# Middle blocks: products joined by accumulation in PSUM, with half down products between them

**Trace summary.** How to read it: one execution, slowest core, us unless ns; L and a number is a source line. 1 busy time by engine, 2 the same in 40 slices (tenths; PEclk the granted TensorE clock), 3 DMA queues, 4 the chain that set the end, 5 groups by cost and what they waited for, 6 DMA issues and landing times.

```text
span 841.7 us, 15092 instructions
## 1 busy us (share of the span) xinstructions
PE 837.3 (99%) x5876; PEld 714.5 (85%) x5876; DVE 551.0 (65%) x1020; ACT 355.6 (42%) x557; POOL 294.0 (35%) x278
## 2 busy tenths in 40 slices
PE   9999999999999999999999999999999999999998
PEld 8788888898889888888888888888888888888886
DVE  5656567666755576555855563667889898898831
ACT  2444343333322243223422233355566676766632
POOL 2687555445332253225221222246431113211000
PEclk9999999999999999999999999999999999999999
DMA  9934358854444435444444304210175544456351
GB/s 341 386 118 143 129 175 307 273 197 150 153 137 127 151 114 165 161 137 127 131 133 142 111 26 150 100 38 13 50 231 172 176 148 151 162 183 182 112 181 57
DMA packets 75592, 129.21 MB, mean 154 GB/s; under 512 B 7552, under 2 KB 25984, under 8 KB 75520
## 3 DMA queue, kind: packets, MB, share of 16 engines
q1 hardware_dynamic: 74944, 127.71, 46.5%
q10 hardware_dynamic: 576, 0.52, 0.2%
HBM read 94.65 MB, written 33.55 MB: 152 GB/s over the span
## 4 chain that ended last, share of the span: by engine, by line
PE 99%; ACT 0%; DVE 0%; issue 0%
PE acc L671 32%; PE h L575 19%; PE o_ps L1482 16%; PE p L1374 14%; PE h L641 10%; PE att L508 2%; PE att L520 2%; PE att L534 1%; PE att L552 1%; PE acc L692 1%; PE att L544 1%; PE acc L520 0%; PE h L658 0%; PE att L500 0%; PE h L500 0%; ACT o L1501 0%
## 5 line engine op out<-in xcount | busy, mean ns | idle before, releaser
L671 PE MATMUL acc<-g_hi,w 128*128 128x512 f32 x768 | 258.8, 398 | 0.0
L1147 POOL TENSOR_TENSOR g_lo<-g_raw,g_hi 128x512 fp32r<-128x512 f32 x96 | 130.6, 1360 | 309.6 <-ACT g_hi L715 309.6
L671 PEld LDWEIGHTS acc<-g_hi,w 128*128 128x128 f32 x768 | 144.1, 188 | 34.6 <-issue 3.4
L785 ACT ACTIVATE g_raw<-g_raw,half_bias 128x512 f32<-128x512 f32 x96 | 69.3, 722 | 230.7 <-DVE g_raw L997 230.7
L1010 DVE TENSOR_TENSOR h<-h 128x256 f32<-128x256 f32 x192 | 81.1, 422 | 106.0 <-PE h L575 76.5
L671 PE MATMUL acc<-g_lo,w 128*128 128x512 f32 x384 | 149.8, 390 | 0.0
L715 ACT ACTIVATE g_hi<-g_raw 128x512 fp32r<-128x512 f32 x96 | 60.7, 633 | 86.8 <-DVE g_raw L1002 86.7
L575 PE MATMUL h<-x_hi,s 128*128 128x256 f32 x512 | 93.8, 281 | 0.0
L997 DVE TENSOR_SCALAR g_raw<-h 128x512 f32<-128x512 f32 x96 | 53.5, 557 | 57.1 <-PE acc L671 55.7
L1002 DVE TENSOR_TENSOR g_raw<-h,g_raw 128x512 f32<-128x512 f32 x96 | 68.6, 714 | 24.0 <-ACT g_raw L785 23.9
L575 PEld LDWEIGHTS h<-x_hi,s 128*128 128x128 f32 x512 | 81.1, 189 | 2.5
(11 more groups left out here) (144 smaller groups left out, 1489.8 us busy)
## 6 DMA issues: line engine op xcount, KB each, us to landing
s<-w_sums SPq DMA_DIRECT2D x128, 256.0 KB, 2.8
z<-zq SPq DMA_DIRECT2D x24, 512.0 KB, 2.8
zt<-z SPq DMA_DIRECT2D x92, 128.0 KB, 3.0
kT<-in_kT SPq DMA_DIRECT2D x24, 256.0 KB, 3.3
q<-in_q SPq DMA_DIRECT2D x24, 256.0 KB, 2.8
v<-in_v SPq DMA_DIRECT2D x24, 256.0 KB, 3.5
w_sums<-s_made SPq DMA_DIRECT2D x6, 1024.0 KB, 5.1
x2T<-y SPq DMA_DIRECT2D x24, 256.0 KB, 2.7
```

What stands on the lines that cost most here:

```text
L671: last = mm(acc[m][:, :], ww, gg[:, f % 2, :], start=f == 0 and t == 0, stop=f == FT1 - 1 and t == 2)
L785: nc.scalar.activation(gate[:, f % 2, :], gate[:, f % 2, :], ACT.Square, bias=half_bias[:, 0:1], scale=0.5).then_inc(sem["squared"], 1)
L1147: tt(g[1][:, f % 2, :], gate[:, f % 2, :], g[0][:, f % 2, :].bitcast(F32), ALU.subtract)\
```

**Timings so far.**

- time, median of 3: 843.97 us (843.2 to 844.18)
- the profiled execution's own time: 843.57 us
- its span: 841.7 us
- TensorE matmul, weight load busy: 837.3 us (99%), 714.5 us (85%)
- VectorE, ScalarE, GpSimd busy: 551.0 us (65%), 355.6 us (42%), 294.0 us (35%)
- granted TensorE clock: 1.00

**Task.**

```python
# q, k, v: (4, 8, 768, 64); retention with a decay per head, then two feed-forward layers
for t in range(S):
    state = gamma * state + einsum('bhd,bhe->bhde', k[:, :, t], v[:, :, t])
    y[:, :, t] = scale * einsum('bhd,bhde->bhe', q[:, :, t], state)
x = y as (3072, 512)                        # tokens x (heads * head_dim)
h = x @ w_in                                # (512, 2048)
g = where(h >= 1, h, where(h <= -1, 0, (h + 1)**2 / 4))
x = g @ w_out                               # (2048, 512)
h = x @ w_in2                               # (512, 1024)
s = h * softmax(h)
out = ((s - mean(s)) / sqrt(var(s) + 1e-6) * g_ln) @ w_out2
```

**Modification.** In the middle blocks P1 opens a chain of accumulation in one PSUM region: ScalarE copies P1 out, P6 is added onto it by TensorE (U2, copied out), then P7 (read by h22's join), then P4, and the whole is copied out as h21. P3 is added in the same way onto P5, which is copied out before. VectorE keeps three joins a pair of seven, ScalarE makes four copies instead of one. The order of the products is 1, 2, 6, 5, 3, 7, 4, and t3's place in the order of x's parts moves. The down products of a pair run in halves: the second half of one from before after P2, and the two halves of the even tile's after P5 and P7; the first half of the odd tile's stands at the end. In the first pair of all the order is another. `g_raw` gets a place of its own, so the clamp waits for the low part made (`g_lo`) and the high copy for the down product (`g_used`). The evacuation in a block's second pair stands behind the high copy on ScalarE and behind h11's join on VectorE.

```diff
 LAST_Q = FPAIRS * len(SEVEN)
-P_ORDER = (1, 2, 7, 6, 5, 3, 4)
+P_ORDER = (1, 2, 6, 5, 3, 7, 4)
+COPIES = ("P1", "U2", "P5", "h21")
+JOINS = ("h11", "h12", "h22")
 S_USER = (7, 6, 5, 3)
 PREPARE_AT = (4, 7, 10)
 AHEAD = len(PREPARE_AT)
...
 
+def copied(q, name):
+
+    return len(COPIES) * q + COPIES.index(name) + 1
+
+
+def joined(q, name):
+
+    return len(JOINS) * q + JOINS.index(name) + 1
+
+
 def pair_number(blk, p):
     return (blk - SEVEN[0]) * FPAIRS + p
 
...
-X_ORDER = (("t3", "b11", "b21", "t2", "t1", "b22", "t4"), ("b11", "b21", "t3", "t2", "t1", "b22", "t4"))
+X_ORDER = (("t3", "b11", "b21", "t2", "t1", "b22", "t4"), ("b11", "b21", "t2", "t1", "b22", "t3", "t4"))
 
 
...
 
-        half_bank = [hb[n // 2][:, n % 2 * HALF:(n % 2 + 1) * HALF] for n in range(4)]
-        P_PLACE = {1: 0, 2: 1, 6: 2, 7: 3, 5: 0, 3: 1, 4: 2}
+        chain = hb[0][:, LEFT_T]
+        P_PLACE = {1: chain, 6: chain, 7: chain, 4: chain, 2: hb[1][:, LEFT_T], 5: hb[1][:, RIGHT_T],
+                   3: hb[1][:, RIGHT_T]}
+        P_OPENS = (1, 2, 5)
 
         def of_product(p):
-            return half_bank[P_PLACE[p]]
+            return P_PLACE[p]
+
+        h11, h12, h21, h22 = h[:, 0, LEFT_T], h[:, 0, RIGHT_T], h[:, 1, LEFT_T], h[:, 1, RIGHT_T]
 
         def gelu_in(blk, f):
             return h[:, f % 2, :] if blk in SEVEN else hb[f % 2][:, :]
...
                         last = mm(of_product(p), weights(ww, k), x_part(block, xx)[:, k, :],
-                                  start=k == 0 and i == 0, stop=k == 1 and i == 2)
+                                  start=p in P_OPENS and k == 0 and i == 0, stop=k == 1 and i == 2,
+                                  skip_group_check=p not in P_OPENS)
                 last.then_inc(sem["products1"], 1)
 
             def pair(blk, p):
@@ -591,43 +608,50 @@
                     pe.wait_ge(sem["s_loaded"][n], 16 * (q + 1))
                     return lambda part_, k: s[0][:, n, part_, k * P:(k + 1) * P]
 
+                f1_before, f0, f1 = (divmod(blk * FT1 + 2 * p - n, FT1) for n in (3, 2, 1))
+
                 if q:
-                    pe.wait_ge(sem["taken1"], 7 * q)
+                    pe.wait_ge(sem["part1"], copied(q - 1, "h21"))
                 else:
                     pe.wait_ge(sem["gmax"], SEVEN[0] * FT1 - 1)
                 have("b11")
                 product(1, block_of(first, 0), "b11")
+                if q:
+                    pe.wait_ge(sem["taken1"], joined(q - 1, "h12"))
+                else:
+                    down(*f0, (0, 1))
+                    pe.wait_ge(sem["gmax"], SEVEN[0] * FT1)
                 have("b21")
                 product(2, block_of(first, 1), "b21")
-
-                if q == 0:
-                    down(*divmod(blk * FT1 + 2 * p - 2, FT1))
-                    pe.wait_ge(sem["gmax"], SEVEN[0] * FT1)
+                if q:
+                    down(*f1_before, (2, 3))
+                pe.wait_ge(sem["part1"], copied(q, "P1"))
+                have("t2")
+                product(6, sums(1), "t2")
+                pe.wait_ge(sem["taken1"], joined(q, "h11"))
+                have("t1")
+                product(5, sums(2), "t1")
+                attention(blk + 1, 4 * p)
+                down(*f0, (0, 1) if q else (2,))
+                attention(blk + 1, 4 * p + 1)
+                pe.wait_ge(sem["part1"], copied(q, "P5"))
+                have("b22")
+                product(3, sums(3), "b22")
                 have("t3")
                 product(7, sums(0), "t3")
-                have("t2")
-                product(6, sums(1), "t2")
-                attention(blk + 1, 4 * p)
-                if q:
-                    down(*divmod(blk * FT1 + 2 * p - 2, FT1))
-                attention(blk + 1, 4 * p + 1)
-                pe.wait_ge(sem["part1"], q + 1)
-                pe.wait_ge(sem["taken1"], 7 * q + 1)
-                have("t1")
-                product(5, sums(2), "t1")
-                have("b22")
-                product(3, sums(3), "b22")
-                pe.wait_ge(sem["taken1"], 7 * q + 3)
+                down(*f0, (2, 3) if q else (3,))
+                pe.wait_ge(sem["taken1"], joined(q, "h22"))
                 have("t4")
                 product(4, block_of(second, 1), "t4")
                 attention(blk + 1, 4 * p + 2)
-                down(*divmod(blk * FT1 + 2 * p - 1, FT1))
+                down(*f1, (0, 1))
                 attention(blk + 1, 4 * p + 3)
 
             def up(blk, f):
                 n = blk * FT1 + f
                 if blk > SEVEN[0] and f < 2:
-                    pe.wait_ge(sem["taken1"], 7 * LAST_Q)
+                    pe.wait_ge(sem["taken1"], joined(LAST_Q - 1, "h22"))
+                    pe.wait_ge(sem["part1"], copied(LAST_Q - 1, "h21"))
                 else:
                     wait(pe, sem["gmax"], n - 1)
                 if blk == 0:
...
+                for m in ms:
                     if f == 0 and blk:
                         wait(pe, sem["acc_free"][m % 2], 2 * (blk - 1) + m // 2 + 1)
                     cols = slice(m * P, (m + 1) * P)
                     for t, (ww, gg) in enumerate(passes((w[f][:, 2, cols], w[f][:, 3, cols]), g)):
                         last = mm(acc[m][:, :], ww, gg[:, f % 2, :], start=f == 0 and t == 0,
                                   stop=f == FT1 - 1 and t == 2)
-                last.then_inc(sem["g_used"], 1)
+                if ms[-1] == KT - 1:
+                    last.then_inc(sem["g_used"], 1)
 
             def dense(blk):
+                if blk - 1 in SEVEN:
+                    down(blk - 1, FT1 - 3, (2, 3))
                 for f in range(steps(blk)):
                     if blk == 0 and f == 0:
                         first_up()
...
 
-            def copy_first(q):
-                act.wait_ge(sem["products1"], made(q, 2))
-                if q:
+            def copy_product(q, name):
+                if name == "P1" and q:
                     act.wait_ge(sem["gmax"], FT1 + 2 * q - 1)
-                copy(part, of_product(1)).then_inc(sem["part1"], 1)
+                if name == "U2":
+                    act.wait_ge(sem["taken1"], joined(q, "h11"))
+                if name == "P5" and q:
+                    act.wait_ge(sem["gmax"], FT1 + 2 * q)
+                p, place = {"P1": (1, h12), "U2": (6, h12), "P5": (5, h22), "h21": (4, h21)}[name]
+                act.wait_ge(sem["products1"], made(q, p))
+                copy(place, of_product(p)).then_inc(sem["part1"], 1)
 
             def sums_high(i):
                 act.wait_ge(sem["s_summed"], 4 * i + 4)
...
@@ -787,6 +819,7 @@
 
             def high(blk, f):
                 wait(act, sem["gmax"], blk * FT1 + f + 1)
+                wait(act, sem["g_used"], blk * FT1 + f - 1)
                 copy(g[0][:, f % 2, :], gate[:, f % 2, :]).then_inc(sem["g_hi"], 1)
 
             def dense(blk):
...
@@ -826,26 +859,26 @@
                 f = 2 * p
                 more = blk + 1 in SEVEN and p == FPAIRS - 1
                 last = blk + 1 not in SEVEN and p == FPAIRS - 1
+                def x_parts_now(*names):
+                    for name in names:
+                        if more and name != "b12" or last and name in LAST_X:
+                            split_part(blk + 1, name)
+
+                if q:
+                    square(*divmod(blk * FT1 + f - 1, FT1))
+                    copy_product(q, "P1")
+                    high(*divmod(blk * FT1 + f - 1, FT1))
                 if p == 1:
                     evacuate(blk - 1)
-                if q:
-                    copy_first(q)
-                    square(*divmod(blk * FT1 + f - 1, FT1))
-                if more or last:
-                    split_part(blk + 1, "b11")
-                    split_part(blk + 1, "b21")
-                if more:
-                    split_part(blk + 1, "t3")
-                if q:
-                    high(*divmod(blk * FT1 + f - 1, FT1))
-                if more:
-                    for name in ("t2", "t1", "b22", "t4"):
-                        split_part(blk + 1, name)
-                if last:
-                    split_part(blk + 1, "b12")
-                    split_part(blk + 1, "b22")
+                x_parts_now("b11", "b21")
+                copy_product(q, "U2")
+                copy_product(q, "P5")
+                x_parts_now("t2", "t1", "b12", "b22")
                 square(blk, f)
+                x_parts_now("t3")
+                copy_product(q, "h21")
                 high(blk, f)
+                x_parts_now("t4")
                 if q + AHEAD < FPAIRS:
                     sums_high(q + AHEAD)
 
...
@@ -993,7 +1026,7 @@
                 n = blk * FT1 + f
                 if blk not in SEVEN:
                     wait(dve, sem["h_ready"], h_count(blk, f))
-                wait(dve, sem["g_used"], n - 1)
+                wait(dve, sem["g_lo"], n - 1)
                 nc.vector.tensor_scalar(gate[:, f % 2, :], gelu_in(blk, f), 1.0, -1.0, ALU.min, ALU.max)\
```

(86 more changed lines are left out.)

**After the run.** The edit cost 1.6% of the run time.

The changed kernel takes 856.43 us (median of four runs, 854.92 to 859.12) where the kernel before takes 843.65 us in the same comparison: slower by 12.8 us, ratio 1.0155, 95% interval 1.0131 to 1.0179. The profiled execution took 857.93 us, its span is 856.1 us.

What follows compares the result with a forecast made beforehand. The prediction took TensorE to set the time in the middle blocks, with only its waits able to change. Terms -3, +6 and +1 gave +4 us, half of it kept: 846 us, range 840 to 852.

Steps and rivals of the forecast that it cites:

- The direction: Whole kernel: forecast slower, 846 us; chances 0.50 slower, 0.20 within 0.2%, 0.30 faster by over 0.2%.
- TensorE sets the time, and its work stays the same: Middle blocks: TensorE's matmul and down counts stay, about 10.6 us a pair; only its waits can change.
- Block changes cost 6 us, by copy, square and clamp behind the splits: Three changes between middle blocks: P1's copy 1.5 to 2.5 us late for P6, +6 us for three.
- In ordinary pairs P2 and half a down, about 2.1 us, cover this: Ordinary pairs of middle blocks: about 2.1 us of TensorE work covers P6's wait for P1's copy.
- the sum: Middle blocks: -3 us at downs, +6 us at block changes, +1 us at evacuations, together +4 us.
- Down products lose 3 us waiting for the low part of g, and running them in halves later saves it: Some twenty pairs without attention: downs lose 0.1 to 0.2 us waiting for low halves; later pieces save about 3 us.
- The evacuation in each second pair costs 1 us: Second pair of each of four blocks: evacuation freed only after the delayed half down, 0.3 us each, +1 us.
- Half of the sum was kept because the splits might overlap better: Final step: half of the +4 us kept, since splits might overlap better than put, giving 846 us.
- the three terms: Middle blocks: -3 us for downs' waits, +6 us for block changes, +1 us for evacuations.

**Why the prediction was wrong.**

The direction was right and the size was not: 846 us in a range of 840 to 852 were said, 2 us more than before; 856.43 us were measured, 12.8 us more.

The main cause of the measured outcome is the place of one VectorE instruction, the clamp of the odd tile, behind other work in VectorE's queue (a pair is two tiles of d_ff, even and odd; a block has eight pairs). P6, the second product of the chain, adds onto P1 in PSUM, so it may not start before ScalarE has copied P1 out; that copy stands behind the odd tile's square, and the square needs the clamp. The join that makes h11, for which P5 waits, stands behind the same clamp. VectorE reaches the clamp late wherever other work is queued ahead of it: at a block change the low splits of t3 and t4 (sums of quarters of x), in the first middle block the low split of the weight sums. In the changed kernel TensorE stood 10.2 us at P6, in seven waits; before, it stood nowhere in the middle blocks. With the copy put ahead of the square the 10 us only passed on to P5's wait for the join and the time did not fall (859.13 us); with the splits of t3 and t4 put behind the join the waits at the block changes vanished and the time fell to 849.75 us; with the weight sums' work behind the odd tile's part too it fell to 846.56 us, a ratio of 1.0027 to the kernel before (1.0016 to 1.0039).

- *TensorE sets the time, and its work stays the same.* Right: 5876 matmuls in both, and the 53 us that VectorE was spared bought nothing.
- *Block changes cost 6 us, by copy, square and clamp behind the splits.* Right in mechanism and size: P6 came 1.9 us late at each of three, 5.7 us. Part of each came from t4's split, which took 1.36 us beside GpSimd instead of 0.68.
- *"In ordinary pairs P2 and half a down, about 2.1 us, cover this" (the time until P1's copy is made).* This step failed: it holds in the three later blocks, where no pair but the first had a wait at P6, and not in the first middle block; the rows that it leaned on, from 308 to 316 us, come from the third. In the first block VectorE and ScalarE also prepare the weight sums of five later pairs, at the end of a pair and so ahead of the clamp: five pairs are 7.2 us longer than before, a term that the sum put at nothing. With that work and the splits of t3 and t4 moved behind the join, these 7.2 us and the 7.0 us of the block changes (clock included) became 2.6 us.
- *Down products lose 3 us waiting for the low part of g, and running them in halves later saves it.* Wrong by its size. The two late downs that were read, at 310.83 and 315.84 us, lie in the first pair of a block (307.88 to 318.70 us), and were taken for some twenty pairs. In the kernel before, by the distance between starts, 32 of the 63 downs of the middle blocks lose 0.1 us where they follow the retention's matmuls, all of them, and go on losing it after the change; of the other 31 only 6 lose 0.1 to 0.2 us, 0.9 us in all, two in the first pair of each of the later blocks. The timeline of TensorE before shows both kinds, one without loss behind a product (the second matmul 0.23 us later), one behind the retention (0.34 us):

```profile
321.56 0.40 PE L671 MATMUL acc<-g_hi,w 128*128 128x512 f32 x1
321.79 0.39 PE L671 MATMUL acc<-g_lo,w 128*128 128x512 f32 x1
...
335.15 0.50 PE L671 MATMUL acc<-g_hi,w 128*128 128x512 f32 x1
335.49 0.40 PE L671 MATMUL acc<-g_lo,w 128*128 128x512 f32 x1
```

- *The evacuation in each second pair costs 1 us.* Right, at 0.8 us: the second pair of each of the four blocks is 0.2 us longer, in the first block beside its wait (the figure there is from the kernel with all of that work behind the join). The delay stands at the half down behind P5, which now starts just after ScalarE's first evacuation copy, and that copy stands behind a high copy that waits for the delayed half down, as was said. This is read from the traces; no run moved the evacuation alone.
- *What was left out:* the clock. In the profiled execution it fell to half behind one wait, 1.6 us; the two runs with a mean granted clock of 1.00 took 854.92 and 854.94 us, those with 0.998 and 0.996 took 857.93 and 859.12 us.
- *Half of the sum was kept because the splits might overlap better.* They didn't, and nothing in the rows spoke for that: without the halving the three terms give 848 us, still inside the range.

**What to carry to other kernels.**

Joining products in the accumulator takes work off a vector engine, but it turns a result that was read at leisure into a buffer that the tensor engine waits for: follow the copy that frees it back through every queue, and look at what stands ahead of it in each kind of pair, not in the one that was looked at. Where one engine is full without a gap, unburdening another is worth nothing, and each new wait is paid in full. On an engine that works in order, what is queued ahead costs its own waiting too, as in the worst case here, where VectorE stood idle for 1.81 us ahead of the clamp. When a wait is moved and comes back at the next step with the same length, the cause lies further up, in what both steps have in common.

**What the runs showed of the hardware.**

A wait of 1.7 us on a TensorE that was otherwise full was followed, 1.0 us after it had gone on, by 3.4 us at a granted clock of 0.50, that is 1.2 GHz instead of 2.4; the two other waits of the same length, and one of 2.46 us, were not. In the trace of the kernel with the weight sums' split on GpSimd the same happened behind one of its three waits of 1.7 us, again that at the first block change (0.50 from 1.2 us after it, for 3.4 us). With no wait longer than 0.9 us (that split on GpSimd and those of t3 and t4 behind the join) every run had a mean clock of 1.00, and the runs lay within 1.05 us instead of 4.2. The Trainium skill, "TensorE: Matmul & The Clock Gate", section "What's actually happening", says that a clock gate sets the rate by how busy the engine has been recently; this trace agrees in kind (0.50 behind a wait, 1.00 before), and shows that the fall followed some waits of this length and not others.

VectorE's subtraction or maximum of 128x512 with both operands in SBUF took 0.68 or 0.69 us alone, and 1.36 us (t4's split) and 1.59 us (the larger, beside the weight sums' split) when a GpSimd operation had started 0.3 to 0.5 us before: t4's split, started at 218.54 us, ended 0.55 us after GpSimd's 218.06 to 219.35. The Trainium skill, "SBUF — State Buffer", section "Who interferes with whom", says that a VectorE instruction with two SBUF inputs contends with a GpSimd instruction that reads SBUF, and that the order of issue decides which of two blocks; this trace agrees that the later one pays (of those 1.36 us 0.81 lie beside GpSimd's operation and 0.55 behind it, against 0.68 alone), and doesn't show that it stood still all the while, since 0.55 is less than 0.68. It is one of the two things seen ahead of the join when the weight sums' split was moved to GpSimd, which took 3.2 us off the middle blocks where 6.9 had been expected; the other is ScalarE's copy of the sums ahead of the square.
